# Second halves of the first three weights loaded by themselves and later, in attention followed by two feed-forward networks

### What does this kernel compute?

```python
def _attn_ref(q, k, v):                       # q, k, v: (4, 8, 576, 64)
    ... # chunks of 64 tokens
    scores = scale * np.matmul(q_c, k_c.transpose(0, 1, 2, 4, 3))
    scores = scores - np.max(scores, axis=-1, keepdims=True)
    attn = np.exp(scores)
    attn = attn / (np.sum(attn, axis=-1, keepdims=True) + 1e-09)
    out = np.matmul(attn, v_c)
...
def _moe_ref(x, w_in, w_out):                 # x: (2304, 512), w_in: (512, 2048)
    h = x @ w_in
    sp = np.where(h > 20.0, h, np.log1p(np.exp(np.minimum(h, 20.0))))
    g = h * np.tanh(sp)
    return (g @ w_out).astype(np.float32)

def _moe2_ref(x, w_in, w_out):
    h = x @ w_in
    g = np.where(h >= 1, h, np.where(h <= -1, 0.0, (h + 1) ** 2 / 4))
    return (g @ w_out).astype(np.float32)
```

### What does the change do?

The first halves of weights 0 to 2 stay where they were in the queue. The second half of weight 0 is issued once the first block's probabilities are there, and those of 1 and 2 once the values of three blocks are done. Weights 3 and 4 and block 3's v follow them behind that same wait, and weight 5 waits for the first product also. The second halves have semaphores of their own, and ScalarE waits for one half alone in each of its first roundings.

```diff
+        raw_w_out = [sem(f"raw_w_out{i}") for i in range(SUB)]
...
             sp.dma_start(home.v, v_blocks[0]).then_inc(v_in, 16)
-            load_weights(0)
+            sp.dma_start(w_raw[0][:, 0:D], w1_in[0]).then_inc(raw_w[0], 16)
             sp.dma_start(second.v, v_blocks[1]).then_inc(v_in_1, 16)
             sp.wait_ge(s_done, 1)
             load_q_k(SUB, home, q_k_in)
-            load_weights(1)
+            sp.dma_start(w_raw[1][:, 0:D], w1_in[1]).then_inc(raw_w[1], 16)
             sp.dma_start(third.v, v_blocks[2]).then_inc(v_in_2, 16)
-            load_weights(2)
-            sp.wait_ge(s_done, SUB)
+            sp.dma_start(w_raw[2][:, 0:D], w1_in[2]).then_inc(raw_w[2], 16)
+            sp.wait_ge(p_made, 1)
+            sp.dma_start(w_raw[0][:, D:2 * D], w1_out[0]).then_inc(raw_w_out[0], 16)
+            sp.wait_ge(o_done, SUB)
+            for j in range(1, SUB):
+                sp.dma_start(w_raw[j][:, D:2 * D], w1_out[j]).then_inc(raw_w_out[j], 16)
             load_weights(3)
-            sp.wait_ge(o_done, 2)
+            load_weights(4)
             sp.dma_start(home.v, v_blocks[SUB]).then_inc(v_in, 16)
-            sp.wait_ge(o_done, SUB)
-            load_weights(4)
+            sp.wait_ge(h_done, 1)
             load_weights(5)
...
             def split_weights(j):
-                act.wait_ge(raw_w[j % RAW], 32 * (j // RAW + 1))
+                act.wait_ge(raw_w[j % RAW], 32 * (j // RAW) + (16 if j % RAW < SUB else 32))
...
             def split_first_weights(j, part):
 
                 cols = slice(D * part, D * part + D)
-                act.wait_ge(raw_w[j], 32)
+                act.wait_ge((raw_w, raw_w_out)[part][j], 16)
```

### What does the profiler show before the change?

The page is one execution under the profiler, slowest core; times in us unless marked ns, Lnnn a source line. Parts: engine busy times, 40 slices in busy tenths (PEclk is TensorE's granted clock), DMA queues, the critical chain, the costliest instruction groups (busy, mean ns, idle before and its releaser), DMA issues.

```text
span 794.9 us, 14226 instructions
## 1 busy us (share of the span) xinstructions
PE 787.9 (99%) x5866; PEld 769.4 (97%) x5866; DVE 563.0 (71%) x970; ACT 324.0 (41%) x437; POOL 0.7 (0%) x6
## 2 busy tenths in 40 slices
PE   7999999999999999999999999999999999999998
PEld 7999999999999999999999999999999999999998
DVE  6988567546755664664545678768787899899994
ACT  6754122313313231331334446546677543333331
POOL 0000000000000000000000000000000000000000
PEclk9999999999999999999999999999999999999999
DMA  8553244233525333344132252342876547444421
GB/s 295 185 166 113 82 144 139 88 113 135 175 87 169 112 116 113 113 170 173 50 139 93 98 181 104 135 168 110 292 257 205 149 136 216 139 133 133 134 80 54
DMA packets 74657, 113.13 MB, mean 142 GB/s; under 512 B 6240, under 2 KB 47712, under 8 KB 74592
## 3 DMA queue, kind: packets, MB, share of 16 engines
q1 hardware_dynamic: 74160, 111.44, 41.7%
q10 hardware_dynamic: 432, 0.79, 0.3%
HBM read 69.21 MB, written 42.99 MB: 141 GB/s over the span
## 4 chain that ended last, share of the span: by engine, by line
PE 98%; DVE 1%; DMA 0%; ACT 0%; issue 0%
PE ps L666 9%; PE ps L667 8%; PE ps L668 8%; PE ps L649 8%; PE ps L648 8%; PE ps L647 8%; PE ps L702 7%; PE ps L705 7%; PE ps L704 7%; PE ps L813 7%; PE ps L796 4%; PE ps L797 4%; PE ps L795 4%; PE ps L814 3%; PE ps L595 1%; PE ps L563 1%
## 5 line engine op out<-in xcount | busy, mean ns | idle before, releaser
L1001 ACT ACTIVATE raw<-ps 128x384 f32<-128x384 f32 x96 | 47.2, 492 | 256.4 <-PE ps L649 256.3
L666 PE MATMUL ps<-xg_hi,w_all 128*128 128x384 f32 x384 | 130.3, 339 | 0.0
L667 PE MATMUL ps<-xg_lo,w_all 128*128 128x384 f32 x384 | 128.5, 335 | 0.0
L668 PE MATMUL ps<-xg_hi,w_all 128*128 128x384 f32 x384 | 128.4, 334 | 0.0
L649 PE MATMUL ps<-xg_hi,w_all 128*128 128x384 f32 x376 | 125.8, 335 | 0.0
L647 PE MATMUL ps<-xg_hi,w_all 128*128 128x384 f32 x376 | 125.7, 334 | 0.0
L648 PE MATMUL ps<-xg_lo,w_all 128*128 128x384 f32 x376 | 125.7, 334 | 0.0
L1284 DVE CAST xg_hi<-raw 128x384 fp32r<-128x384 f32 x96 | 34.3, 357 | 76.7 <-PE ps L668 76.5
L702 PE MATMUL ps<-xg_hi,w_all 128*128 128x384 f32 x240 | 80.5, 336 | 0.0
L704 PE MATMUL ps<-xg_lo,w_all 128*128 128x384 f32 x240 | 80.3, 335 | 0.0
L705 PE MATMUL ps<-xg_hi,w_all 128*128 128x384 f32 x240 | 80.3, 335 | 0.0
(11 more groups left out here) (132 smaller groups left out, 1582.9 us busy)
## 6 DMA issues: line engine op xcount, KB each, us to landing
g_scratch<-raw SPq DMA_DIRECT2D x48, 384.0 KB, 2.5
raw<-g_scratch SPq DMA_DIRECT2D x144, 128.0 KB, 2.5
sums<-raw SPq DMA_DIRECT2D x16, 896.0 KB, 4.9
raw<-sums SPq DMA_DIRECT2D x16, 896.0 KB, 5.1
raw<-w_in SPq DMA_DIRECT2D x24, 256.0 KB, 3.5
raw<-w_out SPq DMA_DIRECT2D x24, 256.0 KB, 4.5
raw<-q_blocks SPq DMA_DIRECT2D x18, 256.0 KB, 4.9
raw<-v_blocks SPq DMA_DIRECT2D x18, 256.0 KB, 2.8
```

The costliest lines, as they stand in the source:

```text
L666: pe.matmul(bank, wh, gh, start=(s == 0), stop=False)
L667: pe.matmul(bank, wh, gl, start=False, stop=False)
L668: mm = pe.matmul(bank, wl, gh, start=False, stop=(s == CHUNKS - 1))
```

### How fast was the old version?

| | |
|---|---|
| median of 3 runs | 796.73 us (796.69 to 798.1) |
| profiled execution | 796.77 us |
| its span | 794.9 us |
| PE busy | 787.9 us (99%) |
| DVE busy | 563.0 us (71%) |
| ACT busy | 324.0 us (41%) |
| chain that ended last, share of PE | 98% |
| HBM traffic over the span | 141 GB/s |

### Faster or slower?

New time over old: 1.0034, so close to no change.

| | before | after |
|---|---|---|
| median of 16 runs | 796.84 us (796.49 to 798.15) | 799.95 us (798.53 to 801.28) |
| ratio | | 1.0034, 95% interval 1.0027 to 1.0041 |
| profiled execution, its span | 796.77, 794.9 us | 799.34, 797.5 us |
| PE busy | 787.9 us | 788.2 us |

What follows compares the result with a forecast made beforehand. TensorE, busy nearly the whole span, sets the end. Nothing comes back at the start; weight 5's 0.9 us lateness less 0.77 us slack leaves about +0.1 us: 796.8 us, range 796.1 to 797.9.

Steps and rivals of the forecast that it cites:

- No gain at the start: Up to the first weight product at 16.4 us no weight or v load stands on the chain: nothing back there.
- When the loads land: Nine loads from about 16.3 us: first after 2.3 us, then 0.7 us each; weight 5 lands by 24.4 us.
- Who waits for them: ScalarE, rounding weights 4 and 5, wants weight 5 at about 23.5 us: 0.9 us late, passed on to the third gate.
- The slack: Third gate's low part ready 31.34 us, taken by third second product 32.11: 0.77 us; later consumers over a microsecond.
- The other side: Loads at 276 GB/s, weights 3 to 5 2 us late, TensorE pauses 2.5 us: 799.2 us; slower by over 0.2%: 0.09.

### Why was the prediction wrong?

**Main cause.** Nine loads of 262 KB were put together behind the end of the attention, and those of weights 3 and 5 came late. ScalarE, which rounds the weights in its own order, stood 1.31 us before weight 3 and 0.94 before weight 5; VectorE stood 2.33 us behind it (0.16 before the change), and nothing up to 50 us makes up for that, so TensorE was 2.56 us late there, of 2.57 us by which the profiled executions differ. In the five kernels with late loads and unchanged order of roundings, ScalarE's third gate (its activation of the third first product) and TensorE's stretch of work from the attention to 57 us are late by the same time within 0.03 us: 2.51 and 2.54 us for the change, 1.44 and 1.46 with weight 3 issued early again, 1.01 and 1.02 with only the second halves of weights 0 to 2 put off, 0.86 and 0.89 with only weights 3 to 5 and v put off, 1.48 and 1.50 with v behind weight 5.

**No gain at the start: right.** I said that no weight load stands on the way through the attention, so nothing comes back there. The third block's value matmuls start at 15.63 us, against 15.59.

**When the loads land: the step that failed first.** I let the first of the nine land after 2.3 us and one more every 0.7 us. Weight 3 was to be complete by 20.9 us, weight 4 by 22.3, weight 5 by 24.4, and that lateness of 0.9 us less a slack of 0.77 was to leave 0.1 us. The transfers of the kernel after, one answer each, show the time from issue to landing for the second halves of weights 1, 3, 4 and 5, issued at 16.38, 17.70, 18.65 and 20.07:

```profile
raw<-w_out SPq DMA_DIRECT2D x1, 256.0 KB, 2.5
...
raw<-w_out SPq DMA_DIRECT2D x1, 256.0 KB, 4.9
...
raw<-w_out SPq DMA_DIRECT2D x1, 256.0 KB, 5.4
...
raw<-w_out SPq DMA_DIRECT2D x1, 256.0 KB, 5.9
```

That is 18.9, 22.6, 24.05 and 26.0 us: the first as reckoned, the others 1.6 to 1.75 us later. The 0.7 us did not follow from its own premise: 262 KB at the 303 to 361 GB/s that I took take 0.73 to 0.87 us. From 16.38 to 25.97 us the windows show 312 GB/s, 0.84 us a load, which puts weight 3 at 18.9 + 3 x 0.84 = 21.4 us and weight 5 at 18.9 + 8 x 0.84 = 25.6. That is 1.2 of the 1.6 us that weight 5 was late by and 0.5 of the 1.7 of weight 3. Two more things were left out, and no run parts their shares. The queue does not stop for the nine: weight 6 is issued at 21.45, ahead of weight 5's landing, and the 312 GB/s are 2.99 MB, where the nine loads are 2.36 MB. And the issue of weight 5's second half took 1.34 us instead of 0.43. Nor do loads land at an even pace: the second half of weight 3 (22.6) landed no earlier than the first half of weight 4 (18.17 + 4.3 = 22.5), which was issued behind it. The Trainium skill, DMA: Bandwidth & Descriptors, in Queues, rings and completion order, says that one copy is split over up to 16 engines' rings and that each ring is consumed in order; this agrees with such near ties, though no view here shows the sixteen parts.

**Who waits for them.** I counted weight 5 alone, 0.9 us late. Weight 3 was late as well, and the two stops of ScalarE add up to 2.25 us: its third gate started 2.55 us late (30.34 against 27.79). The Trainium skill, Perfetto Trace Analysis, in Per-instruction lifecycle, under Tensor Engine Instruction, has ScalarE and VectorE as strict first-in, first-out engines; the trace agrees, as nothing behind weight 3's rounding ran in those 1.31 us. With weight 3's two loads issued early again the loss was 1.08 us smaller. With v issued behind weight 5, one load fewer ahead of it, it was 1.04 smaller, of which 0.71 is the shorter stop before weight 5. With only the second halves of weights 0 to 2 put off, ScalarE stood 0.88 us before the second half of weight 2, so that even these can be late.

**The slack: a size and a step.** I allowed 0.77 us between the third gate's low part, ready at 31.34 us, and the third second product, which takes it, and over a microsecond for all that follows. The first was measured against a row of the chain that starts at 32.11 us; the timeline has that product's first matmul at 31.95, and a matmul starts 0.14 us after the low part that it waits for (33.89 and 34.03), so 31.95 - 31.34 - 0.14 = 0.47 us were there, and the low part, 2.55 us late, made that product 2.08 us late. I also missed that the fifth first product takes the bank that the third gate empties, which stopped TensorE for 1.41 us. The second was not there at all. In the kernel before, VectorE worked without a stop from 29.25 to 40.9 us. It then stood 2.47 us, but that is no slack: it waits for a rounding of ScalarE, which stands behind an exponential that itself waits for VectorE's subtraction at 39.59. And at 50 us TensorE's weight load already stood waiting for VectorE:

```profile
39.59 0.69 DVE L1232 TENSOR_TENSOR raw<-ps,raw 128x512 f32<-128x512 f32 x1
...
40.31 0.63 ACT L952 ACTIVATE raw<-raw 128x512 f32<-128x512 f32 x1 [0.94 <-DVE raw L1232]
...
42.26 1.05 ACT L981 CAST w_all<-raw 128x1024 fp32r<-128x1024 f32 x1
...
43.34 1.23 DVE L1288 TENSOR_TENSOR w_all<-raw,w_all 128x1024 fp32r<-128x1024 f32 x1 [2.47 <-ACT w_all L981]
...
50.03 0.45 PE L666 MATMUL ps<-xg_hi,w_all 128*128 128x384 f32 x1
...
50.03 0.19 PEld L666 LDWEIGHTS ps<-xg_hi,w_all 128*128 128x128 f32 x1 [0.29 <-DVE xg_lo L1305]
```

After the change all of these came 2.55 to 2.57 us later (the subtraction at 42.14, the stop's end at 45.90 with a stop of 2.46 us, the low part at 51.98 against 49.41), so VectorE's lateness at 40 us reached TensorE whole. Moving weight 5's roundings behind the third gate gave nothing back: the gate came 1.21 us earlier and the loss fell by 0.11 us, and in the kernel before the same move brought the gate 0.94 us forward and lost 0.21. At this new order the late loads cost 2.22 us, for a gate 2.24 us late.

**The other side.** The rival that I named, weights 3 to 5 two microseconds late with a pause of TensorE at each of the first steps, 2.5 us in all and 799.2 us, is close to what happened (1.6 to 1.75 us later than reckoned, 2.57 us between the profiled executions, a median of 799.95 us). A slowdown of over 0.2% had a chance of 0.09, though the pace of the burst was the least certain term of the sum.

**What stays open.** The medians differ by 3.1 us and the profiled executions by 2.57. The attention part varies from run to run: in the eight traces the third values start at 15.59 to 17.03 us. The control (the kernel before with weight 5 split later, the same up to that point) had a median of 797.89 us with a start at 16.81 us, though from there on it lost only 0.21 us by 57 us. The remaining half microsecond may be such starts: 4 of the 16 executions before and 9 of the 16 after took over 1.2 us more than the fastest of theirs, and the two fastest differ by 2.04 us. Whether the change makes late starts more frequent was not tried, and these counts are too few to say.

### What carries over to other kernels?

Before loads are put off to a common point, lay out the whole queue behind that point, with what follows it, and take the time from issue to landing from a burst of the same length. Divide the bytes by the rate anew, too: 0.7 us for 0.84 was most of weight 5's error. Here the time to landing grew from 2.5 us for the first load to 5.9 for the ninth. Read the slack on the engine that passes the data on, as far as the place where the busiest engine first waits for it, not at the next consumer. A late load costs the engines that work in fixed order one for one, and moving a waiting instruction a step down gave nothing back here, with late loads or without. A stop of an engine is slack only if what it waits for does not itself wait for that engine.

### What did the runs show of the hardware?

The same 32 small matmuls of the attention took 0.69 us in some executions and 1.13 in others, at a recorded granted clock of 1.00 in both. In the three traces where all such groups before 9 us took 1.13 us the third values start at 16.81 to 17.03 us, in the two where none did and the record shows no lower clock at 15.59 and 15.63. This moves the whole kernel: in each of the seven traces of changed kernels, the span over that of before is the later start plus the loss of the stretch, within 0.3 us. With weight 3 back in its place the windows did show the lower of the two levels, 0.51 (1.2 GHz) from 8 to 9.5 us, after TensorE had stood 0.52, 0.66 and 0.92 us for q and k (window, length, busy us and count of PE, PEld, DVE, ACT and POOL, granted clock, DMA share, GB/s):

```profile
8.00:9.50 1.50, 1.50 (x35) 1.38 (x36) 0.96 (x2) 1.50 (x9) 0.00 (x0) 0.51 1.06 391
9.50:11.00 1.50, 1.46 (x9) 1.16 (x8) 1.40 (x6) 1.19 (x8) 0.00 (x0) 0.50 1.04 382
11.00:13.00 2.00, 2.00 (x72) 1.91 (x74) 1.86 (x6) 2.00 (x12) 0.00 (x0) 0.89 1.05 387
```

An issue on SyncE's queue that mostly takes 0.33 to 0.43 us took 1.34 us for the last load of the burst of nine. With weight 3 back, v behind weight 5 and weight 5 behind the gate, one issue of the burst took 1.16, 1.19 and 1.42 us. The kernel before has one of 1.34 us too, a q load at 25.06 us behind eight weight loads. What holds it up was not isolated.
